# Attention: the product with V four tile steps behind, five buffers for the parts, and v's low part on VectorE

### What is the reference?

```python
batch, n_heads, seq, head_dim = (4, 8, 576, 64)
scores = scale * np.matmul(q, k.transpose(0, 1, 3, 2))
thresh = np.max(scores, axis=-1, keepdims=True) - tau
scores = np.where(scores >= thresh, scores, -1000000000.0)
scores = scores - np.max(scores, axis=-1, keepdims=True)
attn = np.exp(scores)
attn = attn / (np.sum(attn, axis=-1, keepdims=True) + 1e-09)
attn_out = np.matmul(attn, v).astype(np.float32)
x = attn_out.transpose(0, 2, 1, 3).reshape(B * S, H * D)
x = _moe_ref(x=x, **moe_kwargs)      # top 2 of 8 experts
return _moe2_ref(x=x, **moe2_kwargs) # one wide layer with a leaky activation
```

### Which lines change?

LAG becomes 4. `probs_hi` and `probs_lo` get five buffers in place of four; `probs` keeps four. The product of a head's tail tile (now in step `j == 3`) goes to the front of TensorE's step, and the products of the other tiles stay at the end of theirs. ScalarE copies the accumulator out at the start of step `j == 3`, where it did so late in step `j == 2`, and `o_t` has one buffer in place of two, so the copy waits for the turns of the head before. The low part of v (128x320) is made by VectorE in step `j == 0`, behind the threshold of tile `c`; before, GpSimd made it at the start of its step `j == 0`.

```diff
@@ -28,7 +28,8 @@
     SCALE = float(D) ** -0.5
     TILES = NH * NT
     AHEAD = 8
-    LAG = 3
+    LAG = 4
+    HELD_PROBS = LAG + 1
     PAIRS = 6
     PAIR_AT = TILES - 16
 
@@ -89,11 +90,11 @@
         max_cols = sb("max_cols", [P, NT, D + 4], F32R)
         ident_r = sb("ident_r", [P, P], F32R)
         probs = sb("probs", [P, 4, S])
-        probs_hi = sb("probs_hi", [P, 4, S], F32R)
-        probs_lo = sb("probs_lo", [P, 4, S], F32R)
+        probs_hi = sb("probs_hi", [P, HELD_PROBS, S], F32R)
+        probs_lo = sb("probs_lo", [P, HELD_PROBS, S], F32R)
         v_hi = sb("v_hi", [P, 2, NT, D + 2], F32R)
         v_lo = sb("v_lo", [P, 2, NT, D + 2], F32R)
-        o_t = sb("o_t", [P, 2, SP])
+        o_t = sb("o_t", [P, SP])
         den = sb("den", [P, NT])
         rden = sb("rden", [P, NT])
         x_head = stage[:, :, :].rearrange("p r n -> p (r n)")[:, 0:4 * NT * D].rearrange("p (b t g d) -> p b t g d", b=2, t=NT, g=2)
@@ -397,7 +398,7 @@
 
             return use(kind, i, c) % 3
 
-        FIRST_COUNTS_AT = TILES - 1 + LAG
+        FIRST_COUNTS_AT = TILES + 2
         last_use = use("om", 0, NH + 1)
         first_ps, marks_ps = (ring[:, (last_use + 1) % 3, a, :] for a in range(2))
         first_logits = ring[:, place("lt", 0, 0), 0, 0:FIRST_TILES * 4 * E].rearrange("p (t n) -> p t n", n=4 * E)
@@ -558,8 +559,30 @@
             pe.wait_ge(consts_v, 2)
             pe.wait_ge(max_row_consts, 2)
 
+            def values_product(i, m):
+
+                t, h = m % NT, m // NT
+                if not has(i, m, TILES, SL):
+                    return
+                wait(pe, lo_done, tile(i, m) + 1)
+                if t == 0:
+                    wait(pe, v_split, head(i, h) + 1)
+                    wait(pe, ot_out, head(i, h))
+                if t == FULL:
+                    wait(pe, v_tail_done, head(i, h) + 1)
+                products = ((v_hi, probs_hi), (v_lo, probs_hi), (v_hi, probs_lo)) if t < FULL else ((v_lo, probs_hi), (v_lo, probs_lo))
+                for a in range(2):
+                    half = slice(a * HALF, a * HALF + HALF)
+                    o = o_acc[0:D + 1, a, 0:HALF]
+                    for n, (values, weights) in enumerate(products):
+                        mm = pe.matmul(o, values[:, h % 2, t, 0:D + 1], weights[:, m % HELD_PROBS, half], start=(t == 0 and n == 0),
+                                       stop=(t == FULL and n == 1))
+                mm.then_inc(pv_done, 1)
+
             def slot(i, c):
                 j = c % NT
+                if (c - LAG) % NT == FULL:
+                    values_product(i, c - LAG)
                 if has(i, c + AHEAD, TILES, SL):
                     m = c + AHEAD
                     t, g = m % NT, m // NT
@@ -611,23 +634,8 @@
                         for cc in range(C):
                             mm = pe.transpose(ring[:, place("xt", 0, p), a, cc * P:cc * P + P], x_early[:, 2 * p + a, cc * P:cc * P + P], ident[:, :])
                     mm.then_inc(pair_turned, 1)
-                if has(i, c - LAG, TILES, SL):
-                    m = c - LAG
-                    t, h = m % NT, m // NT
-                    wait(pe, lo_done, tile(i, m) + 1)
-                    if t == 0:
-                        wait(pe, v_split, head(i, h) + 1)
-                        wait(pe, ot_out, head(i, h))
-                    if t == FULL:
-                        wait(pe, v_tail_done, head(i, h) + 1)
-                    products = ((v_hi, probs_hi), (v_lo, probs_hi), (v_hi, probs_lo)) if t < FULL else ((v_lo, probs_hi), (v_lo, probs_lo))
-                    for a in range(2):
-                        half = slice(a * HALF, a * HALF + HALF)
-                        o = o_acc[0:D + 1, a, 0:HALF]
-                        for n, (values, weights) in enumerate(products):
-                            mm = pe.matmul(o, values[:, h % 2, t, 0:D + 1], weights[:, m % 4, half], start=(t == 0 and n == 0),
-                                           stop=(t == FULL and n == 1))
-                    mm.then_inc(pv_done, 1)
+                if (c - LAG) % NT < FULL:
+                    values_product(i, c - LAG)
                 if tile(i, c) == FIRST_LOGITS_AT:
                     place_free(pe, "lt", 0, 0)
                     pe.wait_ge(freed, past("lg", 0, PAIRS - 1))
@@ -660,7 +668,7 @@
                     wait(pe, ot_out, head(i, h) + 1)
                     for t in range(NT):
                         mm = pe.transpose(ring[:, place("om", i, f), 0, t * (D + 2):t * (D + 2) + D + 1],
-                                          o_t[0:D + 1, h % 2, t * P:t * P + P], ident[0:D + 1, 0:D + 1])
+                                          o_t[0:D + 1, t * P:t * P + P], ident[0:D + 1, 0:D + 1])
                     mm.then_inc(o_turned, 1)
             slots(pe, slot)
 
@@ -884,9 +892,17 @@
                     if has(i, c - 1, TILES, SL):
                         m = c - 1
                         wait(act, freed, past("st", i, m))
-                        wait(act, pv_done, tile(i, m) - 3)
-                        act.activation(probs_hi[:, m % 4, :], probs[:, m % 4, :], ACT.Copy).then_inc(hi_done, 1)
-
+                        wait(act, pv_done, tile(i, m) - HELD_PROBS + 1)
+                        act.activation(probs_hi[:, m % HELD_PROBS, :], probs[:, m % 4, :], ACT.Copy).then_inc(hi_done, 1)
+
+                if j == (FULL + LAG) % NT and has(i, c // NT - 1, NH, U):
+                    h = c // NT - 1
+                    if head(i, h) == 0:
+                        act.wait_ge(consts_v, 2)
+                    wait(act, pv_done, tile(i, (h + 1) * NT))
+                    wait(act, o_turned, head(i, h))
+                    act.activation(o_t[0:D + 1, 0:S].rearrange("p (a n) -> p a n", a=2), o_acc[0:D + 1, :, 0:HALF],
+                                   ACT.Copy).then_inc(ot_out, 1)
                 if j == 2:
                     high_parts()
                 exponentials()
@@ -915,14 +931,6 @@
                     act.wait_ge(pair_turned, p + 1)
                     wait(act, pair_logits, p)
                     act.activation(pair_high, ring[:, place("xt", 0, p), :, :], ACT.Copy).then_inc(pair_hi, 1)
-                if j == 2 and has(i, c // NT - 1, NH, U):
-                    h = c // NT - 1
-                    if head(i, h) == 0:
-                        act.wait_ge(consts_v, 2)
-                    wait(act, pv_done, tile(i, (h + 1) * NT))
-                    wait(act, o_turned, head(i, h) - 1)
-                    act.activation(o_t[0:D + 1, h % 2, 0:S].rearrange("p (a n) -> p a n", a=2), o_acc[0:D + 1, :, 0:HALF],
-                                   ACT.Copy).then_inc(ot_out, 1)
                 if j == 1 and has(i, c // NT, NH, U):
                     h = c // NT
                     wait(act, v_split, head(i, h) + 1)
@@ -1171,6 +1179,14 @@
                     dve.tensor_tensor(pair_low, ring[:, place("xt", 0, p), :, :], pair_high.bitcast(F32), ALU.subtract).then_inc(freed, 1)
                 if tile(i, c) == FIRST_LOGITS_AT:
                     first_negative()
+                if j == 0 and has(i, c // NT, NH, U):
+                    h = c // NT
+                    pair, lane = h % U // 2, h % 2
+                    if head(i, h) == 0:
+                        dve.wait_ge(consts_v, 2)
+                    wait(dve, v_hi_done, head(i, h) + 1)
+                    dve.tensor_tensor(v_lo[:, lane, :, 0:D], v_nat[:, pair, lane, :, :],
+                                      v_hi[:, lane, :, 0:D].bitcast(F32), ALU.subtract).then_inc(v_split, 1)
                 if whole_head:
                     g = (c + AHEAD) // NT
                     wait(dve, max_hi, head(i, g) * 2 + 2)
@@ -1450,7 +1466,7 @@
             pool.memset(v_hi[:, :, :, D:D + 1].bitcast(F32), 1.0)
             pool.memset(neg_max[:, :, :, :].bitcast(F32), 0.0)
             pool.memset(max_cols[:, :, 0:D + 2].bitcast(F32), 0.0)
-            pool.memset(o_t[:, :, :], 0.0).then_inc(consts_v, 1)
+            pool.memset(o_t[:, :], 0.0).then_inc(consts_v, 1)
             pool.wait_ge(consts_v, 2)
             pool.memset(q_lo[D:D + 4, 2:U, :].bitcast(F32), 0.0).then_inc(later_row_consts, 1)
             pool.memset(k_ones[D:D + 4, 2:U, :].bitcast(F32), 1.0).then_inc(later_row_consts, 1)
@@ -1463,17 +1479,10 @@
                                    ALU.subtract).then_inc(w_lo, 1)
 
             def slot(i, c):
-                j = c % NT
-                if j == 0 and has(i, c // NT, NH, U):
-                    h = c // NT
-                    pair, lane = h % U // 2, h % 2
-                    wait(pool, v_hi_done, head(i, h) + 1)
-                    pool.tensor_tensor(v_lo[:, lane, :, 0:D], v_nat[:, pair, lane, :, :],
-                                       v_hi[:, lane, :, 0:D].bitcast(F32), ALU.subtract).then_inc(v_split, 1)
                 if has(i, c - 1, TILES, SL):
                     m = c - 1
                     wait(pool, hi_done, tile(i, m) + 1)
```

(2 more changed lines are left out.)

### What does the profiler show before the change?

How to read it: one execution, slowest core, us unless ns; L and a number is a source line. 1 busy time by engine, 2 the same in 40 slices (tenths; PEclk the granted TensorE clock), 3 DMA queues, 4 the chain that set the end, 5 groups by cost and what they waited for, 6 DMA issues and landing times.

```text
span 1276.3 us, 20214 instructions
## 1 busy us (share of the span) xinstructions
PE 1233.1 (97%) x7666; PEld 1128.8 (88%) x7666; DVE 624.1 (49%) x1254; ACT 531.0 (42%) x953; POOL 570.7 (45%) x411
## 2 busy tenths in 40 slices
PE   7999999999989999999999999999999999999998
PEld 6899999999868889999989998988999999899997
DVE  7888888888778112121212112125454536445443
ACT  6777787777752333233323334323221112112211
POOL 7999999999650635253343434444510101000000
PEclk8999999999989899999999999999999999999999
DMA  6545454544340433342434334353321102000000
GB/s 190 136 129 141 121 149 114 142 121 130 112 113 15 150 115 132 100 149 76 156 95 135 122 101 140 100 158 116 105 65 38 34 1 75 16 0 25 17 1 25
DMA packets 71408, 123.11 MB, mean 96 GB/s; under 512 B 11936, under 2 KB 30880, under 8 KB 71328
## 3 DMA queue, kind: packets, MB, share of 16 engines
q1 hardware_dynamic: 57856, 87.69, 24.0%
q0 software_dynamic: 6080, 19.93, 4.9%
q10 hardware_dynamic: 7392, 14.42, 3.0%
HBM read 82.43 MB, written 19.92 MB: 80 GB/s over the span
## 4 chain that ended last, share of the span: by engine, by line
PE 83%; POOL 6%; ACT 5%; DVE 3%; issue 2%; DMA 1%; ACTq 0%; DVEq 0%
PE h_ps L772 32%; PE y_ps L789 11%; PE y_ps L790 10%; PE y_ps L791 10%; PE o_acc L628 6%; POOL probs_lo L1476 3%; PE ring L579 2%; PE ring L592 2%; PE ring L580 2%; PE ring L593 2%; PE t_ps L750 2%; ACT probs_hi L888 1%; ACT qk_parts L896 1%; POOL region_a L1486 1%; ACT probs L880 1%
## 5 line engine op out<-in xcount | busy, mean ns | idle before, releaser
L772 PE MATMUL h_ps<-x_hi,region_a 128*128 128x384 f32 (+1 forms) x1408 | 338.8, 313 | 3.7 <-DVE x_lo L1368 3.7
L772 PEld LDWEIGHTS h_ps<-x_hi,region_a 128*128 128x128 f32 x1408 | 244.0, 189 | 9.4 <-DVE x_lo L1368 4.3
L1476 POOL TENSOR_TENSOR probs_lo<-probs,probs_hi 128x576 fp32r<-128x576 f32 x160 | 226.7, 1426 | 41.4 <-ACT probs_hi L888 41.2
L772 PE MATMUL h_ps<-x_lo,region_a 128*128 128x384 f32 (+1 forms) x704 | 218.7, 311 | 0.0
L1378 DVE SCALAR_TENSOR_TENSOR h_lo<-h_ps,h_hi 128x256 fp32r<-128x256 f32 (+1 forms) x128 | 62.6, 490 | 302.1 <-ACT h_hi L993 302.1
L996 ACT ACTIVATE h_hi<-act_out 128x384 fp32r<-128x384 f32 (+1 forms) x112 | 53.7, 480 | 305.9 <-DVE act_out L1389 305.9
L789 PE MATMUL y_ps<-region_b,h_hi 128*128 128x512 f32 x436 | 172.5, 396 | 1.5 <-DVE h_lo L1395 1.5
L791 PE MATMUL y_ps<-region_b,h_lo 128*128 128x512 f32 x436 | 170.8, 392 | 0.0
L790 PE MATMUL y_ps<-region_b,h_hi 128*128 128x512 f32 x436 | 170.8, 392 | 0.0
L1462 POOL TENSOR_TENSOR region_b<-stage,region_b 128x1024 fp32r<-128x1024 f32 x40 | 95.8, 2398 | 141.2 <-ACT region_b L869 141.1
L993 ACT ACTIVATE h_hi<-h_ps 128x256 fp32r<-128x256 f32 (+1 forms) x128 | 55.8, 437 | 237.7 <-PE h_ps L772 233.4
(11 more groups left out here) (241 smaller groups left out, 2408.2 us busy)
## 6 DMA issues: line engine op xcount, KB each, us to landing
stage<-in_moe_w SPq DMA_DIRECT2D x56, 512.0 KB, 3.7
qk_parts<-qk_parts SPq DMA_DIRECT2D x120, 160.0 KB, 2.5
qk_raw<-in_qk SPq DMA_DIRECT2D x32, 320.0 KB, 3.4
expert_rows<-rows_out ACTq DMA_DIRECT2D x8, 768.0 KB, 3.8
v_nat<-in_v SPq DMA_DIRECT2D x16, 320.0 KB, 3.3
early<-in_moe_w SPq DMA_DIRECT2D x16, 256.0 KB, 4.3
x_rows<-stage SPq DMA_DIRECT2D x16, 256.0 KB, 3.0
expert_rows<-rows_out ACTq DMA_DIRECT2D x8, 512.0 KB, 2.8
```

The costliest lines, as they stand in the source:

```text
L772: mm = pe.matmul(h_ps[:, c % 2, 0:width], wt, x[kind][:, cc, :], start=(n == 0), stop=(n == 3 * C - 1))
L1476: pool.tensor_tensor(probs_lo[:, m % 4, :], probs[:, m % 4, :], probs_hi[:, m % 4, :].bitcast(F32), ALU.subtract).then_inc(lo_done, 1)
```

### How fast was the old version?

| | |
|---|---|
| time, median of 3 | 1278.32 us (1275.55 to 1278.98) |
| profiled execution, span | 1276.3 us |
| TensorE busy | 1233.1 us (97%) |
| GpSimd busy | 570.7 us (45%) |
| VectorE busy | 624.1 us (49%) |
| ScalarE busy | 531.0 us (42%) |

### What was predicted before the run?

TensorE was taken as the first bound (10.0 us of a 10.68 us head), GpSimd close behind (9.6). About 0.4 us off 31 heads, 12 us, with under 1 us lost once to the lag, gave 1266 us, range 1256 to 1276.

### What happened to the run time?

New time over old: 1.0219, so slower.

The changed kernel took 1304.83 us (median of 4 runs, 1300.54 to 1308.06) against 1278.65 us for the kernel before in the same session: a ratio of 1.0219, with a 95% interval of 1.0204 to 1.0235. By the two medians that is 26 us slower (a quotient of 1.0205, at the lower end of the interval), and outside the predicted range. The profiled execution's span is 1301.7 us, at a mean granted TensorE clock of 0.991 of full speed (before: 1276.3 us, 0.990).

What follows compares the result with a forecast made beforehand.

Steps and rivals of the forecast that it cites:

- the price of the moved operation: Attention, v's low part on VectorE: adds about 0.49 us a head, taken from the product of the same 128x320 shape.
- VectorE was counted as having room: Attention: VectorE goes from 8.8 to 9.3 us a head, still under TensorE's 10.0.
- The forecast of the slower side: VectorE's extra 0.49 us lands on the loop bounding the score ring, half seen in 32 heads: 1286 us; slower chance 0.09.
- The relief of GpSimd: Attention: 0.81 us of each head leaves GpSimd, close behind the bound at 9.6 us, which then has 8.8.
- The forecast's two waits: In front of the first product: TensorE waits for the low part and the accumulator's copy, 3.3 and 5.3 us.
- its head of 10.68 us: Length of an attention head, from two tail copies of the accumulator two heads apart, at 193.60 and 214.97 us.
- The deeper lag: Attention: gives the low part one more step to arrive; costs under 1 us once, at attention's end.
- The predicted 0.4 us a head (12 us): Of 0.68 us a head between period and TensorE's busy time, about 0.4 goes, over 31 heads: 12 us.
- the rest being jitter: What stays of the 0.68 us a head after 0.4 goes: jitter of the ring of three places.
- TensorE's own busy time put at 10.0: Attention, the first bound: TensorE's 37.45 us busy of 40 make 10.0 us of a head.
- as forecast of where the change acts: The change acts in attention; the expert layers don't change.

### Why was the prediction wrong?

**The main cause.** The change made the kernel 26 us slower (1304.83 against 1278.65 us by the medians, ratio 1.0219) because the subtraction that makes v's low part, once on VectorE, waits for the GpSimd operation that is in flight. It takes 0.48 us when GpSimd is idle and 1.65 us in the median. Moving this one operation alone, in the kernel before, gave 1307.82 us (1.0243). Putting in its place a VectorE operation of the same shape with one SBUF operand, which took 0.476 us, brought that to 1275.64 us (1.0002), and the changed kernel to 1279.66 us (1.0025). So the contention costs 25 us with the rest of the change and 31 us without it, and 0.48 us of work added to VectorE, taken together with 0.81 us off GpSimd, costs nothing that can be seen: the new order is at 1.0025 with it and without it, the old at 1.0002 with it. The loss beyond the contention, 0.0025 or 3 us, belongs to the rest of the change.

**The step that failed most: the price of the moved operation.** The prediction put 0.49 us a head on VectorE, taken from an elementwise product (`stage`) of the same 128x320 shape. Shape and engine agreed, but that product reads its large operand from PSUM, and the subtraction reads both from SBUF. The measured term is 1.62 us in the mean. The trace shows the mechanism: one started at 203.30 us, 0.12 us behind a GpSimd subtraction that ended at 204.61 us, and ended at 204.96 us, 0.35 us after it. The rule is stated by the Trainium skill, "SBUF — State Buffer", section "Who interferes with whom": "A DVE instruction with two SBUF inputs contends with a GpSimd instruction that reads SBUF", and the section calls the port pair that the two engines share an exclusive lock. By that rule the moved operation would wait in this kernel wherever GpSimd is busy, and the trace agrees with it, with 1.65 us beside a busy GpSimd and 0.48 us beside an idle one. The same section says that a `tensor_reduce` never contends on trn2; the changed kernel with a reduction in the subtraction's place agrees, at 0.474 to 0.479 us in all 32 cases, 30 of them beside a busy GpSimd.

**Why it cost the whole.** VectorE was counted as having room, 9.3 us of work in a head of 10.7. It came out at 36.19 busy us in 40, which is 10.3 us of a head of 11.37, and the operation lies ahead of the row maxima whose end frees a place in the ring of scores. TensorE waited there for 15.9 us in front of matmuls and 22.0 us in front of weight loads, the same stalls seen by two views. The forecast of the slower side named the loop through this ring, with the threshold as the release that is late. The trace has mostly the row maxima (22.0 us, and 7.9 us for the threshold), and 1286 us was too little because the operation was still priced at 0.49 us. Of the 1.14 us added to it by the wait, 0.69 us reached the period (11.40 against 10.71 us with the one-operand operation); the rest fell into idle time of VectorE, which went from 1.50 to 1.08 us a head between these two kernels (60 to 300 us).

**The relief of GpSimd: wrong.** The prediction took GpSimd, at 9.6 of 10.7 us a head, as close to the bound, and counted on 0.81 us less to shorten the wait of the product. In the kernel before, with v's low part taken off GpSimd and 0.48 us of one-operand work put on VectorE, the time was 1275.64 against 1275.13 us. The product's weight loads still waited 18.1 us for the low part in 32 cases, where it was 18.5 us before. A high share of busy time was not a bound: GpSimd waited for the high part 60.9 us in place of 41.2, so the low part's way through exponential, threshold and high part mostly sets when it arrives, and TensorE went on waiting for that and for the copy of the accumulator (6.2 us). The forecast's two waits, 3.3 and 5.3 us, were said to be those of the first product alone, but the row counts 256 matmuls, those with v's high part of all four full tiles of each head. That its head of 10.68 us comes from two heads matters less: over 24 it is 10.60.

**The deeper lag: right in its mechanism, worth nothing in time.** The waits of the product did go, from 18.5 us to 2.0 us with the new lag and v's low part on GpSimd. The predicted 0.4 us a head (12 us) was given back at the ring of three places: with the tail's product moved ahead of the scores in step `j == 3` (the fourth of a head's five), TensorE has 0.80 us less to do between the transposed scores of that step and the reuse of its places, and it waited 15.5 us in 29 cases for the threshold. That kernel, with the new lag and order and v's low part on GpSimd, took 1280.41 us, 1.0025 of the one before. Putting a product into this gap moved the wait to the next release (14.5 us in 26 cases, for the division that empties the turns' place) and left the time at 1282.08 us. The step that failed here is the 0.4 us a head that should go, with only "the rest being jitter" left to the ring: the wait of the old order was real, about 0.6 us a head (18.5 us over 32 heads), but the new order has its own at the ring, 0.5 us a head (15.5 us over 32).

**What held.** No kernel here went under 10.5 us a head, with TensorE's own busy time put at 10.0. The loss is in attention, as forecast of where the change acts: the first 36-matmul run of the expert layers began at 413.28 us in place of 386.95 us, 26.3 us later, and the whole profiled span is 25.4 us longer. Whether another order with a lag of four, one that clears both releases at the ring, would give the 12 us was not tried.

### What carries over to other kernels?

Price an operation that moves to VectorE from a row that has its operands in the same memories, not only its shape; if it reads two operands from SBUF while GpSimd is busy, count the rest of the GpSimd operation in flight on top. A lag that removes a wait for a late operand has to be checked against the buffers that the moved work was spacing out: list what TensorE does between the filling of a place and its reuse, in the old order and in the new. A busy share of 90% on a second engine does not say that relieving it helps; look at whether the wait for it ends with its own work or with what feeds it.

### What did the runs show of the hardware that was not expected?

The wait is for whole operations. In the changed kernel 30 of the 32 moved subtractions overlapped with GpSimd, and each of them ended 0.35 us after the end of a GpSimd operation, whatever was left of that operation when it started; the 0.35 us is somewhat less than the 0.48 us that the subtraction takes alone.

Once, a VectorE operation was passed over. At 29.63 us it had to wait for a GpSimd operation that ended at 30.55 us, then through the next one too, the first of a pair that started at 30.52 us; it took 2.65 us in all and ended at 32.28 us. In much the same place at 214.71 us it got in between two GpSimd operations and took 1.30 us, and there the second GpSimd subtraction took 1.67 us in place of 1.43:

```profile
214.71 1.30 DVE L1188 TENSOR_TENSOR v_lo<-v_nat,v_hi 128x320 fp32r<-128x320 f32 x1
...
215.62 1.67 POOL L1485 TENSOR_TENSOR probs_lo<-probs,probs_hi 128x576 fp32r<-128x576 f32 x1
```

So GpSimd can be the one that waits as well. What decides between the two cases these runs don't show.
